# Second MoE: probabilities applied to the rows of h, y summed in PSUM over a pass; attention steps reordered

### Which function is being tuned?

```python
def _moe2_ref(x, w_gate, w1, w2):            # N 3072, D 384, E 8, F 1024
    logits = x @ w_gate
    P = np.exp(logits - logits.max())
    for _ in range(8):
        P /= P.sum(1, keepdims=True) + 1e-09
        P /= P.sum(0, keepdims=True) + 1e-09
        P *= N / E
    out = np.zeros((N, D))
    for e in range(E):
        h = np.maximum(x @ w1[e], 0.0)
        ye = h @ w2[e]
        out += P[:, e:e + 1] * ye
    return out

def reference(**kw):
    attn_out = _attn_ref(r, k, v, w, u)      # a decayed state per head, 4 x 8 heads, 768 tokens
    x = attn_out.transpose(0, 2, 1, 3).reshape(B * S, H * D)
    x = _moe_ref(x, w1, w2, w3, w_out)       # ((x@w1) * (x@w2)) @ w3 @ w_out
    return _moe2_ref(x, w_gate, w1, w2)
```

### What was edited?

The probabilities of experts 2 to 7 of the first pass, and of all experts of the later passes, are multiplied into the rows of h (`scale`, on VectorE, relu and product in one instruction) before the two parts are made. So their y need no product of their own and are added up in PSUM over all of these experts; VectorE copies them out once, or adds them once to the result in the first pass. Experts 0 and 1 of the first pass are still taken as before, since the probabilities aren't ready. The probabilities have two buffers instead of one, tmp three tiles instead of five. The low parts are made later in the group, each at a step named in `SPLIT_IN`. In the attention's steps 3 to 5, ScalarE's high part of ab comes ahead of the copies of y, and one half of the product of k and r moves from step 4 to step 3 on VectorE.

```diff
-    W2_RING, TMP = 4, 5
+    W2_RING, TMP = 4, 3
...
+        UNSCALED = 2
+        SPANS = [(0, 0, 1), (0, 1, 2), (0, UNSCALED, E)] + [(st, 0, E) for st in range(1, NST)]
...
-        Y = 6 * E * NST
+        Y = 6 * len(SPANS)
...
+        is_scaled = lambda G: slice_no(G) >= UNSCALED * NF
...
             def add_y(n):
                 T, d = y_tile(n)
                 pool.wait_ge(y_taken, n + 1)
-                if n // 6 % E == 0:
+                if n < 6:
...
-                    plus(y_acc(n), y_acc(n), tmp[:, tmp_no(n) % TMP, :]).then_inc(y_added, 1)
+                    plus(y_acc(n), y_acc(n), tmp[:, (n - 6) % TMP, :]).then_inc(y_added, 1)
...
                     if k == 3:
+                        if n >= 0:
+                            take_ab(n)
                         copy_last_y(u - 1)
                         copy_y(u - 1)
...
             def take_h(G, p):
                 b = LAST_ADDED[p]
-                act.wait_ge(added, add_no(G, p))
+                if is_scaled(G):
+                    act.wait_ge(scaled, scale_no(G, b))
+                else:
+                    act.wait_ge(added, add_no(G, p))
...
-                if u + 1 < U and k in (4, 5):
-                    make_ruk(u + 1, k - 4)
+                if u + 1 < U and k in (3, 5):
+                    make_ruk(u + 1, k // 5)
...
             def take_y(n):
                 T, d = y_tile(n)
                 dve.wait_ge(projected, last_projection(n) + 1)
-                if n // 6 % E == 0:
-                    ve.tensor_copy(y_acc(n), ps[:, y_bank(T, d), :]).then_inc(y_taken, 1)
+                v, y = n // 6, ps[:, y_bank(T, d), :]
+                if v == 1:
+                    dve.wait_ge(p_loaded[1], p_need(1))
+                    if n - 6 >= TMP:
+                        dve.wait_ge(y_added, n - TMP + 1)
+                    ve.tensor_tensor(tmp[:, (n - 6) % TMP, :], y, Pb[1][:, T, :], ALU.mult).then_inc(y_taken, 1)
+                elif v == UNSCALED:
+                    dve.wait_ge(y_added, n - 5)
+                    ve.tensor_tensor(y_acc(n), y_acc(n), y, ALU.add).then_inc(y_taken, 1)
                 else:
...
+                    ve.tensor_copy(y_acc(n), y).then_inc(y_taken, 1)
+
+            def scale(G, p):
+
+                if not is_scaled(G):
+                    return
+                b = LAST_ADDED[p] if G % NG else p // 3
+                k = expert_no(G, b)
+                t = tb[:, t_of(G, b), :]
+                dve.wait_ge(p_loaded[k % 2], p_need(k))
+                if G % NG:
+                    what = t
+                    dve.wait_ge(added, add_no(G, p))
+                else:
+                    what = S_ps if b == 0 else R_ps
+                    dve.wait_ge(multiplied, product_no(G, p))
+                ve.scalar_tensor_tensor(out=t, in0=what, scalar=0.0, in1=Pb[k % 2][:, 1 - b % 2, :],
+                                        op0=ALU.max, op1=ALU.mult).then_inc(scaled, 1)
+
+            SPLIT_IN = {R1: S4, R2: S5, S6: R2, R4: S7}
...
+                    if p < 2 and G > 0 and (g == 0 or g > 1):
+                        end_of_group(G - 1, p)
...
+                    if g and p in SPLIT_IN:
+                        split_after(G, SPLIT_IN[p])
+                    if g and p in LAST_ADDED and p not in (R4, S8):
+                        scale(G, p)
+                    if g and p == S8:
+                        scale(G, R4)
...
             def project(n):
...
+                v = span_of(G // NG, f // NF)
+                first, last = NF * SPANS[v][1], NF * SPANS[v][2] - 1
+                if f == first:
+                    if v:
+                        pe.wait_ge(y_taken, 6 * (v - 1) + 3 * (1 - T) + d + 1)
...
                 triple(ps[:, y_bank(T, d), :], w2[:, m % W2_RING, 0, cols], w2[:, m % W2_RING, 1, cols], h_hi[:, slot, :], h_lo[:, slot, :],
-                       f % NF == 0, f % NF == NF - 1).then_inc(projected, 1)
+                       f == first, f == last).then_inc(projected, 1)
...
                 if i in (0, NJ):
-                    pe.wait_ge(y_added, Y - 3 if T else Y)
+                    pe.wait_ge(y_taken, Y - 3 if T else Y)
```

More of the change, by code:

```diff
@@ L208, in build_program @@
         spot = [W_lo_at + 2 * size_of([P, D])]
-        Pb = sbs("Pb", [P, 2, TW])
+        Pb0 = sbs("Pb0", [P, 2, TW])
         w2_raw = sbs("w2_raw", [P, 3, D])
@@ L219, in build_program @@
         tmp = sbs("tmp", [P, TMP, TW])
+        Pb = [Pb0, sbs("Pb1", [P, 2, TW])]
         end_of(W_at)
@@ L248, in build_program @@
         w3_loaded = [sem(f"w3_loaded{i}") for i in range(RAW)]
-        w_loaded, u_loaded, consts_loaded, left_loaded, wout_loaded, wg_loaded, first_loaded, p_stored, p_loaded = map(
-            sem, ["w_loaded", "u_loaded", "consts_loaded", "left_loaded", "wout_loaded", "wg_loaded", "first_loaded", "p_stored", "p_loaded"])
+        w_loaded, u_loaded, consts_loaded, left_loaded, wout_loaded, wg_loaded, first_loaded, p_stored = map(
+            sem, ["w_loaded", "u_loaded", "consts_loaded", "left_loaded", "wout_loaded", "wg_loaded", "first_loaded", "p_stored"])
+        p_loaded = [sem(f"p_loaded{i}") for i in range(2)]
         w2_loaded = [sem(f"w2_loaded{i}") for i in range(2)]
@@ L272, in build_program @@
                   "w2_hi_made", "w2_split"])
-        multiplied, copied, added, h_hi_made, h_split, projected, y_taken, y_added, turned, turned_copied, stored = map(
-            sem, ["multiplied", "copied", "added", "h_hi_made", "h_split", "projected", "y_taken", "y_added", "turned",
+        multiplied, copied, added, scaled, h_hi_made, h_split, projected, y_taken, y_added, turned, turned_copied, stored = map(
+            sem, ["multiplied", "copied", "added", "scaled", "h_hi_made", "h_split", "projected", "y_taken", "y_added", "turned",
                   "turned_copied", "stored"])
@@ L338, in build_program @@
         step_before = dict(zip(steps[1:], steps))
+        UNSCALED = 2
+        SPANS = [(0, 0, 1), (0, 1, 2), (0, UNSCALED, E)] + [(st, 0, E) for st in range(1, NST)]
+        span_of = lambda st, e: next(v for v, (s, first, end) in enumerate(SPANS) if s == st and first <= e < end)
+        group_of = lambda st, f: NG * st + (f + 2) // 3
         def last_projection(n):
[L342 to L345, removed]
+            v, o = divmod(n, 6)
+            st, _, end = SPANS[v]
+            f = NF * end - 1
+            G = group_of(st, f)
             return 3 * (block_no(G) + 2 * (f - first_f(G))) + o
-        Y = 6 * E * NST
+        Y = 6 * len(SPANS)
         y_at = {n: next((x for x in steps if projections(*x) > last_projection(n)), None) for n in range(Y)}
@@ L351, in build_program @@
         y_tile = lambda n: (1 - n % 6 // 3, n % 3)
-        tmp_no = lambda n: 6 * ((E - 1) * (n // (6 * E)) + n // 6 % E - 1) + n % 6
-        y_of_tmp = lambda m: 6 * (E * (m // (6 * (E - 1))) + m // 6 % (E - 1) + 1) + m % 6
+        y_of_st = lambda st: 6 * (len(SPANS) - NST + 1 + st)
+        is_scaled = lambda G: slice_no(G) >= UNSCALED * NF
+        scale_no = lambda G, b: h_no(G, b) - 2 * UNSCALED * NF
+        expert_no = lambda G, b: (slice_no(G) + b // 2) // NF
+        p_need = lambda k: 16 * (k // 2 + 1)
+        assert UNSCALED * NF == slice_no(group_of(0, UNSCALED * NF))
+        P_FREE = {}
+        for k in range(UNSCALED + 2, E * NST):
+            P_FREE[group_of((k - 2) // E, NF * ((k - 2) % E) + NF - 1) + 2] = (k, 2 * NF * (k - 1 - UNSCALED))
         def pieces(G):
@@ L371, in build_program @@
         assert len(COLUMNS_AT) == SINKHORN
-        per_group = lambda G: 0 if G == 0 else 2 if G == P_TURN[0] + 1 else 3 if any(y_at[n] and y_at[n][0] == G for n in range(6, Y)) else 4
+        per_group = lambda G: 0 if G == 0 else 2 if G == P_TURN[0] + 1 else 3
         made_before = [min(LAST_BATCH, BEFORE + sum(per_group(i) for i in range(G))) for G in range(NG + 1)]
@@ L377, in build_program @@
         x_tile = lambda st, i: x2[:, i // 2, ST * st + TW * (i % 2):ST * st + TW * (i % 2) + TW]
-        y_acc = lambda n: x_tile(n // (6 * E), 2 * y_tile(n)[1] + y_tile(n)[0])
+        y_acc = lambda n: x_tile(SPANS[n // 6][0], 2 * y_tile(n)[1] + y_tile(n)[0])
         turns_in = lambda s: [i for i in range(2 * NF) if W_FROM - 1 + HB * i // W_EACH == s]
@@ L385, in build_program @@
         by_pair = lambda t: t.rearrange("p (g n) -> p g n", g=PAIRS)
-        t_of = lambda G, b: b if b < 5 else 5 + full_no(G) % 2
+        t_of = lambda G, b: (b if b < 5 else 5 + full_no(G) % 2) if G % NG else 5 + (full_no(G - 1) + 1 + b) % 2
         END_BANKS = (0, 1, 4, 5)
@@ L527, in store_p, with load_p @@
                     sp.dma_start(p_rows[:, :, j, :].rearrange("s e t -> e s t"), p_turned[E * j:E * j + E, :, :]).then_inc(p_stored, 16)
-            def load_p(st, e):
-                rows = p_rows[st, e].rearrange("n t -> (n t)").partition_broadcast(P)
-                sp.dma_start(Pb[:, :, :].rearrange("p k t -> p (k t)"), rows).then_inc(p_loaded, 16)
+            def load_p(k):
```

(98 more changed lines are left out.)

### What did one profiled run look like?

How to read it: one execution, slowest core, us unless ns; L and a number is a source line. 1 busy time by engine, 2 the same in 40 slices (tenths; PEclk the granted TensorE clock), 3 DMA queues, 4 the chain that set the end, 5 groups by cost and what they waited for, 6 DMA issues and landing times.

```text
span 2095.7 us, 40062 instructions
## 1 busy us (share of the span) xinstructions
PE 2024.5 (97%) x16048; PEld 1679.1 (80%) x16048; DVE 1230.6 (59%) x1891; ACT 802.0 (38%) x1448; POOL 770.5 (37%) x1011
## 2 busy tenths in 40 slices
PE   7899999999999989999999999999999999999998
PEld 4699999899877768778778888788877888878877
DVE  3677777774686665656664554554465554455454
ACT  4555555554433333333343333333343333333332
POOL 2375775771476576664240111110142110111111
PEclk9999999999999999999999999999999999999999
DMA  8443343331266667665444454434443444443432
GB/s 207 94 121 111 101 123 112 96 106 29 76 229 225 245 207 256 233 231 197 164 136 156 138 174 142 145 131 164 139 155 113 150 138 173 139 156 131 162 130 101
DMA packets 118584, 316.10 MB, mean 151 GB/s; under 512 B 11920, under 2 KB 45616, under 8 KB 118400
## 3 DMA queue, kind: packets, MB, share of 16 engines
q1 hardware_dynamic: 102768, 259.38, 38.4%
q0 software_dynamic: 14944, 53.68, 7.4%
q10 hardware_dynamic: 688, 0.48, 0.1%
HBM read 239.87 MB, written 71.27 MB: 148 GB/s over the span
## 4 chain that ended last, share of the span: by engine, by line
PE 55%; issue 25%; DVE 8%; POOL 5%; DMA 3%; ACT 3%; SPq 0%; POOLq 0%; ACTq 0%; DVEq 0%
PE ps L1502 13%; PE ps L1504 13%; PE ps L1503 13%; PE ps L1306 3%; PE ps L1307 3%; PE ps L1308 3%; POOL x L716 2%; PE ps L1329 2%; PE ps L1379 2%; DVE h_lo L1239 1%; DVE R L1082 1%; PE ps L1418 1%; DMA w_rows<-batch 1%; DVE xs_lo L1047 1%; DMA w_raw<-w 1%
## 5 line engine op out<-in xcount | busy, mean ns | idle before, releaser
L716 POOL TENSOR_TENSOR x<-x,tmp 128x512 f32<-128x512 f32 x126 | 168.0, 1359 | 803.4 <-DVE tmp L1252 802.1
L1504 PE MATMUL ps<-h_hi,w 128*128 128x512 f32 x1152 | 456.1, 396 | 0.0
L1502 PE MATMUL ps<-h_hi,w 128*128 128x512 f32 x1152 | 455.3, 395 | 0.0
L1503 PE MATMUL ps<-h_lo,w 128*128 128x512 f32 x1152 | 455.0, 395 | 0.0
L794 ACT ACTIVATE tb<-ps 128x512 f32<-128x512 f32 x378 | 226.4, 599 | 515.3 <-PE ps L1504 495.4
L983 ACT ACTIVATE h_hi<-tb 128x512 fp32r<-128x512 f32 x378 | 238.7, 632 | 458.7 <-DVE tb L1234 246.7
L1230 DVE TENSOR_TENSOR tb<-tb,ps 128x512 f32<-128x512 f32 x252 | 172.2, 685 | 289.6 <-PE ps L1504 284.3
L1239 DVE SCALAR_TENSOR_TENSOR h_lo<-tb,h_hi 128x512 fp32r<-128x512 f32 x378 | 306.0, 811 | 41.4 <-ACT h_hi L983 35.6
L1234 DVE TENSOR_TENSOR tb<-ps,tb 128x512 f32<-128x512 f32 x252 | 173.8, 691 | 233.6 <-PE ps L1504 232.5
L1503 PEld LDWEIGHTS ps<-h_lo,w 128*128 128x128 f32 x1152 | 218.0, 189 | 51.5
L1502 PEld LDWEIGHTS ps<-h_hi,w 128*128 128x128 f32 x1152 | 217.1, 188 | 50.7
(11 more groups left out here) (155 smaller groups left out, 3258.5 us busy)
## 6 DMA issues: line engine op xcount, KB each, us to landing
early<-w_rows SPq DMA_DIRECT2D x63, 1024.0 KB, 5.5
late<-w_rows SPq DMA_DIRECT2D x63, 896.0 KB, 5.2
w<-w_rows SPq DMA_DIRECT2D x128, 384.0 KB, 4.3
w_rows<-batch POOLq DMA_DIRECT2D x105, 384.0 KB, 3.6
w_rows<-w SPq DMA_DIRECT2D x64, 384.0 KB, 2.6
Pb<-p_rows SPq DMA_DIRECT2D x24, 512.0 KB, 6.2
w_raw<-w POOLq DMA_DIRECT2D x16, 576.0 KB, 6.1
w_raw<-w SPq DMA_DIRECT2D x16, 576.0 KB, 5.0
```

The lines of the kernel that those rows point to most:

```text
L716: return gp.tensor_tensor(to, a, b, ALU.add)
L1502: mm(o, w_hi, x_hi, start=start, stop=False, skip_group_check=True)
L1503: mm(o, w_hi, x_lo, start=False, stop=False, skip_group_check=True)
L1504: return mm(o, w_lo, x_hi, start=False, stop=stop, skip_group_check=True)
```

### What were the times without the change?

| | us |
|---|---|
| median of 3 runs | 2099.29 (2094.85 to 2099.54) |
| the profiled execution | 2097.74 |
| its span | 2095.7 |
| TensorE busy (matmul) | 2024.5, 97% |
| VectorE busy | 1230.6, 59% |
| ScalarE busy | 802.0, 38% |
| GpSimd busy | 770.5, 37% |

### What was expected?

TensorE was taken to bound the second MoE, with gains only where it issues fewer matmuls. Sum: 2099 - 14 - 2 - 4 - 3 + 4 = 2080 us, range 2066 to 2095; faster by over 0.3%: 0.84.

### Did it help?

Faster: a run takes 0.94% less time than it did.

The changed kernel took 2077.41 us in the median of 4 runs (2073.27 to 2079.88), the kernel before 2097.1 us in 4 runs beside it. The ratio is 0.9906 with a 95% interval of 0.9886 to 0.9926: faster by 19.7 us. The profiled execution took 2073.27 us, the quickest of its kernel, so differences of the two traces (24.3 us between their spans) are a few us larger than that of the medians.

A forecast was written before the change was run, and what follows sets the result against it.

The forecast's parts named there:

- GpSimd's additions at the ends of experts: First pass of the second MoE: holes of 9.4 and 4.6 us close, -14 us, and about -2 us at other boundaries.
- VectorE's wait for one of five tmp tiles: First hole, first pass: GpSimd's six additions take 7.48 us, VectorE waits 3.86 us for tmp, TensorE runs dry behind it.
- its 4.6 us in the sum: Second hole, at the next expert boundary of the first pass: 68 matmuls where 88 fit, 20 x 0.229 us lost.
- The added products of probabilities and h: VectorE, second MoE: six products of about 0.69 us per three blocks, ahead of bank-freeing additions; with fewer tmp buffers, +4 us.
- The strongest rival in the prediction: VectorE's queue delays bank freeing half a microsecond in some 56 groups: 28 against 23 us saved, 2108 us; slower: 0.08.
- The end: Kernel's end: VectorE adds y itself, done at 2086.7 instead of GpSimd's 2090.83, -4 us.
- The attention: Attention: starting one product of k and r a step earlier may save a quarter of TensorE's key waits, -3 us.
- one listed wait: Attention: TensorE waits 11.1 us in ten waits for the scaled keys, the basis of the -3 us.

### Why the time was near the forecast, and where its steps were wrong

The change was forecast to bring 19 us (2080 us) and brought 19.7 us (2077.41, ratio 0.9906, 0.9886 to 0.9926). Two causes of about equal size carry it: the attention's steps are reordered, and in the second MoE most of GpSimd's additions of y are gone. With the attention's reordering alone the kernel before took 2086.38 instead of 2094.79 us; with the second MoE's part alone it took 2086.09 us. Below, thin additions or thin scaling mean a kernel in which this operation is cut to 8 of 512 columns, and a figure by the marks is a difference between single traces; the same code differs there by up to 7.5 us in the first pass (423.8 to 431.3 us in four traces). The terms of the sum, one by one:

- GpSimd's additions at the ends of experts, forecast to have cost 16 us in the first pass, 14 from the matmuls missing in two stretches and 2 for smaller ones. The size was about right: with thin additions in the kernel before, the first pass behind the routing was 14.9 us shorter (11.7 to 19.2 against the four traces). The way was named wrongly in the main. I blamed VectorE's wait for one of five tmp tiles. With thin additions VectorE waited 8.1 us for tmp instead of 3.9, and the holes were gone but for some 8 matmuls; behind one such wait of 4.39 us TensorE stood 1.67 us. What stood was a single instruction, the low part of h, with both inputs in SBUF: 6.31 us instead of 0.69, during six additions on GpSimd, and 4.15 us during three. The additions of the product banks waited behind it, and TensorE 6.76 and 2.58 us for them. The first block came again, with 6.32 us, in three other traces with this second MoE, the second in none of them, so its 4.6 us in the sum rest on one execution.
- The Trainium skill, in "SBUF — State Buffer", section "Who interferes with whom", says that a VectorE instruction with two SBUF inputs contends with a GpSimd instruction that reads SBUF, and that the contention is an exclusive lock. The trace agrees with its 6.31 and 4.15 us. The section has whoever issues first hold the lock for its whole instruction; here VectorE stood behind a series of six instructions of about 1.25 us each, and the measurement decides. The products of y into tmp, with one input in PSUM, kept their mean of 0.68 us.
- The added products of probabilities and h, forecast at 4 us. This is the step that failed most: cut to 8 columns in the changed kernel they gave 2065.3 us, 9 to 12 us less than the whole one (9.4 between the traces, 10 by the ratios, 12.1 by medians of two sets of runs), and 8.4 us of that by the marks of the trace lie in the first pass. I had reckoned their load as an average over VectorE's time (127 of 200 us forecast, 119.34 measured in a full stretch, where it did no harm). In the first pass VectorE also makes the low parts of w2, and GpSimd works beside it. There the product takes 830 ns in the mean instead of 694, and from 655 to 1055 us VectorE is busy 291.48 of 400 us instead of 244.12. So of the 14.9 us that the additions cost, the first pass kept 5.5: TensorE stood still 16.3 us there before and 13.2 us after, against 6.3 us with thin additions before and 6.8 us with thin scaling after.
- The strongest rival in the prediction had VectorE's longer queue delay the banks by half a microsecond in each of some 56 groups, 28 us, and 2108 us in all. (28 us against the 23 saved is 2104; 2108 keeps the 4 us of the sum as well.) In the first pass it came true in size: by thin scaling 8.4 us, over its 16 groups with scaling about 0.5 us for each. In the later passes, of 22 groups each, it did not: 1.2 and 0.8 us.
- The end, forecast at 4 us: 4.5 us, by the last pass. From the start of VectorE's work on the last six tiles to the start of the last copy of the output it was 9.8 us before and 6.0 after. VectorE copies six tiles in 4.10 us, and the output is turned right behind it. With GpSimd's additions made thin in the kernel before, the last pass was 6.6 us shorter.
- The attention, forecast at 3 us, a quarter of TensorE's wait for the scaled keys. It is 8.4 us by the medians, with the reordering alone, and 8.6 us over eleven units by the marks. I judged the reordering by the moved product of k and r alone and by one listed wait. The other move took 27 us from VectorE's wait for the high part of ab, which ScalarE had made only behind its copies of y. Neither does it alone: the high part first gave a ratio of 0.9988 (0.9973 to 1.0003), the moved product 0.9994 (0.998 to 1.0008), and both together 0.9955 (0.9938 to 0.9972). The pair has to stand for the gain: by the marks the eleven units are 2.1 and 1.9 us shorter with one move and 8.6 with both. With the high part first alone, VectorE's wait for TensorE's scores grew from 4.5 to 32.5 us and TensorE's wait for the keys stayed at 9.6 us; with both it was 5.5. Why it takes both is not shown further.
- The routing, from the last yT to the turned probabilities, was not in the sum. Of eight kernels traced, it took 130.8, 131.1 and 131.9 us in the three with the second MoE's change and 133.9 to 138.4 us in the five without it, about 5 us less in the mean. It isn't the scaling and isn't the additions, as the thin version of each keeps the length of its group or is above it. The later low parts of h, and GpSimd's weight batches, of which the changed kernel makes three in each such group where the kernel before made four, are left as causes; they weren't separated.

So the nearness of the sum comes in part from errors that cancel: the price of the products is 5 to 8 us too low, and the attention and the routing are each about 5 us too low as gains. That part was luck.

Two things stay open. The first yT came at 75.3 to 76.1 us in five kernels and at 78.6 to 79.5 us in the three with neither move in the attention. The moved product can act that early, but the high part of ab isn't made yet in those steps, so its kernel's 76.1 us has no explanation here. And what would close the new hole at expert 1's end (68 matmuls from 690 to 710 us, 76 with thin scaling, 88 in the trace before) is not shown. More tmp tiles would not: from 684 to 712 us VectorE waits for none. It is busy 16.64 of the 20 us, and TensorE waits 1.47, 1.23 and 1.12 us for its additions of the banks.

### What carries over to other kernels?

Before blaming a buffer for a stall, look at the duration of each instruction in it: one that lasts nine times its median, as here 6.31 against 0.69 us, was held up while it ran, and no wait in the profile says so. An added instruction is to be priced in the busiest stage and not in the average one; a version with the same queue and semaphores but 8 columns gives most of its price in one experiment. Two moves in a chain over three engines can be worth about 2 us each alone and over 8 us together, so they are tried together before either is dropped. And a hole in one trace is looked for in a second one before it is counted: of the two here, one recurred.

### What did the runs show of the hardware that I had not expected?

VectorE's instruction with two SBUF inputs did not get its turn between GpSimd's additions: it started at 776.04 us in a series that lasted from 773.91 to 781.39 us and ended at 782.35. A series of instructions on GpSimd, about 1.25 us each, held it like one long one. The same boundary shows it in three other traces: 6.32 us each, beside six additions in 7.49 us. With the additions 8 columns wide the longest low part of h from 655 to 1055 us took 1817 ns instead of 6309. After the 6.76 us in which TensorE stood in the trace before, it went on at a granted clock of 0.50 (1.2 instead of 2.4 GHz) and came back to 1.00 before 791 us. By stretch (us, then PE, PEld, DVE, ACT, POOL busy, granted clock, DMA share, GB/s):

```profile
783.00:785.00 2.00, 2.00 (x5) 1.61 (x6) 1.55 (x3) 1.63 (x3) 1.86 (x4) 0.50 0.00 0
785.00:787.00 2.00, 2.00 (x6) 1.53 (x5) 1.80 (x3) 0.00 (x0) 1.70 (x3) 0.50 0.00 0
787.00:789.00 2.00, 2.00 (x7) 1.61 (x6) 0.00 (x0) 0.60 (x1) 0.53 (x1) 0.63 0.85 300
789.00:791.00 2.00, 2.00 (x11) 1.59 (x10) 1.00 (x2) 0.63 (x1) 0.00 (x0) 1.00 0.91 224
```

It ran 5 to 7 matmuls in 2 us where 9 fit, so the stall cost more than its length: 9.4 us by the matmuls missing. After the change the three stretches of 20 us shown of the first pass are at 1.00.
